# Second MLP: ScalarE casts the second group's operands, VectorE's operand work split in two, a gate low half placed behind the next step's sum, and the last blocks in another order

### What is the reference?

```python
def _moe2_ref(x, w_in, w_out):          # x 1536 x 512, w_in 512 x 2048, w_out 2048 x 512, all float32
    h = x @ w_in
    relu6 = np.clip(h + 3.0, 0.0, 6.0)
    g = h * relu6 / 6.0
    return (g @ w_out).astype(np.float32)
```

### What was edited?

The seven high halves of the second group's operands are cast by ScalarE (`upper_second`) instead of VectorE. VectorE's part of an operand is in two pieces: `sum_second` ahead of `lower_gate(k, 0)`, `lower_second` behind `lower_gate(k, 1)`. `upper_gate(k, 3)` and `lower_gate(k, 3)` move out of step k to the middle of step k + 1, behind `copy_bank` and `add_bank` of v_sum. In the last step TensorE takes the gate blocks in the order 1, 2 and then 0 and 3 interleaved by row tile.

```diff
--- before.py
+++ after.py
@@ -341,7 +341,7 @@
 
         def block_used(k, q):
 
-            return 4 * k + q + 1
+            return 4 * k + 1 + ((1, 2, 0, 3).index(q) if k == STEPS - 1 else q)
 
         def row_complete(engine, g, t):
 
@@ -359,6 +359,23 @@
 
             at = SEQ * g + HALF * half
             return y_raw[:, 2 * c:2 * c + 2, at:at + HALF]
+
+        y_early, y_late = (y_raw[:, 0:2, HALF * n:HALF * (n + 1)] for n in range(2))
+        second_from = ((T1, y_early, quadrant(1, 0, 1), quadrant(1, 0, 0)),
+                       (T3, quadrant(1, 0, 1), quadrant(1, 1, 1), quadrant(1, 0, 1)),
+                       (T2, y_late, quadrant(1, 1, 1), y_early),
+                       (T4, y_early, quadrant(1, 1, 0), y_late),
+                       (B11, quadrant(1, 0, 0), None, None),
+                       (B21, quadrant(1, 1, 0), None, None),
+                       (B22, quadrant(1, 1, 1), None, None))
+
+        def second_operands(k):
+
+            return {6: (5, 6)}.get(k, (k - 1,) if 1 <= k < 6 else ())
+
+        def left_over(k):
+
+            return () if k == 0 else (2, 3) if k == 1 else (3,)
 
         block = ctx.enter_context(nc.Block())
 
@@ -812,6 +829,15 @@
                 after(act, stored[t], 16 * g)
                 nc.scalar.activation(y_out[t][:, :], rows_ps[t][:, :], ACT.Copy).then_inc(row_copied[1], 1)
 
+            def upper_second(n):
+
+                o, src, *_ = second_from[n]
+                if n == 0:
+                    act.wait_ge(first_xb, 7)
+                if n < 4:
+                    act.wait_ge(second_sums, n + 1)
+                nc.scalar.activation(xb_hi[1][:, o, :, :], src, ACT.Copy).then_inc(second_xb_hi, 1)
+
             def gates(k):
 
                 if k >= 1:
@@ -824,9 +850,8 @@
                 copy_bank(k, v_sum, 1, 4, 1)
                 if 1 <= k < STEPS - 1:
                     upper_in(k + 1)
-                if k == 1:
-                    upper_gate(k - 1, 2)
-                    upper_gate(k - 1, 3)
+                for q in left_over(k):
+                    upper_gate(k - 1, q)
                 relu(k, 1, v_sum)
                 relu(k, 3, h_ps[0][:, 0:HALF])
                 relu(k, 2, u_sum[1])
@@ -835,13 +860,14 @@
                     return
                 upper_gate(k, 0)
                 upper_out(k)
+                for n in second_operands(k):
+                    upper_second(n)
                 upper_gate(k, 1)
                 upper_gate(k, 2)
                 if k == FPAIRS:
                     copy_row(0, 3)
                     copy_row(0, 5)
                     copy_row(0, 1)
-                upper_gate(k, 3)
 
 
             take_turned(NTILE - 4)
@@ -878,6 +904,7 @@
             copy_bank(0, u_sum[1], 0, 3, 2)
             for k in range(STEPS):
                 gates(k)
+            upper_gate(STEPS - 1, 3)
             for t in (3, 5, 1):
                 copy_row(1, t)
             t = COPIED[-1]
@@ -1086,26 +1113,20 @@
                 after(dve, stored[t], 16 * g)
                 nc.vector.tensor_copy(y_out[t][:, :], rows_ps[t][:, :]).then_inc(row_copied[0], 1)
 
-            early, late = (y_raw[:, 0:2, HALF * n:HALF * (n + 1)] for n in range(2))
-
-            def second_operand(n):
-
-                o, src, a, b = ((T1, early, quadrant(1, 0, 1), quadrant(1, 0, 0)),
-                                (T3, quadrant(1, 0, 1), quadrant(1, 1, 1), quadrant(1, 0, 1)),
-                                (T2, late, quadrant(1, 1, 1), early),
-                                (T4, early, quadrant(1, 1, 0), late),
-                                (B11, quadrant(1, 0, 0), None, None),
-                                (B21, quadrant(1, 1, 0), None, None),
-                                (B22, quadrant(1, 1, 1), None, None))[n]
+            def sum_second(n):
+
+                o, src, a, b = second_from[n]
                 if n == 0:
                     dve.wait_ge(first_xb, 7)
                     dve.wait_ge(y_kept, KEPT)
                     dve.wait_ge(y_free, KT * (CHUNKS + 1) - KEPT)
-                after(dve, second_xb, n)
                 if a is not None:
+                    after(dve, second_xb, n)
                     nc.vector.tensor_tensor(src, a, b, ALU.subtract).then_inc(second_sums, 1)
-                    dve.wait_ge(second_sums, n + 1)
-                nc.vector.tensor_copy(xb_hi[1][:, o, :, :], src).then_inc(second_xb_hi, 1)
+
+            def lower_second(n):
+
+                o, src, *_ = second_from[n]
                 dve.wait_ge(second_xb_hi, n + 1)
                 nc.vector.tensor_tensor(xb_lo[1][:, o, :, :], src, xb_hi[1][:, o, :, :].bitcast(F32), ALU.subtract)\
                     .then_inc(second_xb, 1)
@@ -1125,9 +1146,8 @@
                     lower_gate(k, 0)
                     keep_y(1)
                 add_bank(k, v_sum, 0, 5, 3)
-                if k == 1:
-                    lower_gate(k - 1, 2)
-                    lower_gate(k - 1, 3)
+                for q in left_over(k):
+                    lower_gate(k - 1, q)
                 relu6_product(k, 1, v_sum)
                 add_bank(k, u_sum[1], 1, 6, 2)
                 relu6_product(k, 3, h_ps[0][:, 0:HALF])
@@ -1135,19 +1155,16 @@
                 if k == 0:
                     lower_gate(k, 1)
                     return
-                if k < FPAIRS - 1:
-                    second_operand(k - 1)
+                for n in second_operands(k):
+                    sum_second(n)
                 lower_gate(k, 0)
-                if k == FPAIRS - 2:
-                    second_operand(k)
                 lower_gate(k, 1)
+                for n in second_operands(k):
+                    lower_second(n)
                 lower_gate(k, 2)
                 if k == FPAIRS:
-                    copy_row(0, 4)
-                    copy_row(0, 0)
-                lower_gate(k, 3)
-                if k == FPAIRS:
-                    copy_row(0, 2)
+                    for t in (4, 0, 2):
+                        copy_row(0, t)
 
             dve.wait_ge(act_setup, 1)
             invert(NTILE - 1, NTILE - 1)
@@ -1177,6 +1194,7 @@
             lower_g(CHUNKS * FT - 1, 1)
             for k in range(STEPS):
                 gates(k)
+            lower_gate(STEPS - 1, 3)
             for t in (4, 0, 2):
                 copy_row(1, t)
 
@@ -1423,15 +1441,18 @@
             chunk(CHUNKS - 1, last=True)
             for p in range(3, 7):
                 multiply(0, p)
-            for k in range(STEPS):
+            for k in range(STEPS - 1):
                 if k == 0:
                     weigh_gate(k, 0)
-                if k + 1 < STEPS:
-                    for p in range(7):
-                        multiply(k + 1, p)
-                for q in range(4):
-                    if k or q:
-                        weigh_gate(k, q)
+                for p in range(7):
+                    multiply(k + 1, p)
+                for q in range(1 if k == 0 else 0, 4):
+                    weigh_gate(k, q)
+            weigh_gate(STEPS - 1, 1)
+            weigh_gate(STEPS - 1, 2)
+            for i in range(GROUP):
+                weigh_gate(STEPS - 1, 0, (i,))
+                weigh_gate(STEPS - 1, 3, (i,))
 
 
 _INS = ["q", "k", "v", "proj", "moe_w_in", "moe_w_out", "moe_a", "moe_b", "moe2_w_in", "moe2_w_out"]
```

### Where does the old version spend its time?

The page is one execution under the profiler, slowest core; times in us unless marked ns, Lnnn a source line. Parts: engine busy times, 40 slices in busy tenths (PEclk is TensorE's granted clock), DMA queues, the critical chain, the costliest instruction groups (busy, mean ns, idle before and its releaser), DMA issues.

```text
span 758.1 us, 11379 instructions
## 1 busy us (share of the span) xinstructions
PE 738.5 (97%) x3820; PEld 595.1 (78%) x3820; DVE 583.3 (77%) x979; ACT 494.3 (65%) x869; POOL 350.6 (46%) x322
## 2 busy tenths in 40 slices
PE   8999999999999999999999999997999989999997
PEld 4676666667667888888888888896888979889996
DVE  7977878778767888888888888866887866666562
ACT  6877678677767888776677767654544446555552
POOL 3544454555422544000003453645776766777641
PEclk9999999999999999999999999998999999999999
DMA  7554544533202332000000100101221214122102
GB/s 190 123 154 122 141 106 130 142 102 76 66 1 56 84 111 56 1 0 0 0 0 0 57 1 0 56 28 57 66 74 55 84 57 138 57 73 93 58 29 84
DMA packets 45506, 51.71 MB, mean 68 GB/s; under 512 B 4416, under 2 KB 31760, under 8 KB 45456
## 3 DMA queue, kind: packets, MB, share of 16 engines
q1 hardware_dynamic: 45136, 50.54, 23.8%
q10 hardware_dynamic: 320, 0.53, 0.3%
HBM read 35.00 MB, written 3.15 MB: 50 GB/s over the span
## 4 chain that ended last, share of the span: by engine, by line
PE 86%; DVE 9%; issue 2%; ACT 2%; DMA 1%; SPq 0%; ACTq 0%; DVEq 0%
PE y_ps L1343 17%; PE h_ps L1392 13%; PE y_ps L1414 9%; PE o_ps L1257 9%; PE t_ps L1239 8%; PE h_ps L1273 6%; PE h_ps L1275 6%; PE h_ps L1274 6%; PE r_ps L1414 5%; PE s_ps L1229 4%; PE s_ps L1225 4%; DVE gate_lo L1079 2%; DVE probs L946 2%; DVE xb_hi L1108 1%; DVE xb_lo L1110 1%
## 5 line engine op out<-in xcount | busy, mean ns | idle before, releaser
L544 POOL TENSOR_SCALAR probs<-probs,row_inv 128x768 f32<-128x768 f32 x96 | 94.4, 985 | 106.7 <-DVE row_inv L951 106.7
L1343 PE MATMUL y_ps<-g_hi,slot 128*128 128x512 f32 x384 | 126.1, 389 | 0.0
L613 POOL TENSOR_TENSOR in_lo<-in_raw,in_hi 128x448 fp32r<-128x448 f32 x64 | 80.9, 1295 | 72.5 <-ACT in_hi L773 72.5
L946 DVE TENSOR_SCALAR_CACHE_REDUCE probs<-s_ps 128x768 f32<-128x768 f32 x96 | 91.7, 956 | 21.5 <-PE t_ps L1239 18.7
L657 ACT ACTIVATE probs<-probs,least 128x768 f32<-128x768 f32 x96 | 89.5, 932 | 4.1 <-DVE probs L946 3.3
L1239 PEld LDWEIGHTS t_ps<-ident,probs 128*128 128x128 f32 x576 | 63.2, 141 | 31.9 <-issue 23.3
L1392 PE MATMUL h_ps<-xb_hi,in_hi 128*128 128x384 f32 x224 | 77.4, 345 | 10.7 <-DVE u_sums L1066 10.7
L1079 DVE SCALAR_TENSOR_TENSOR gate_lo<-t_gate,gate_hi 128x384 fp32r<-128x384 f32 x64 | 69.5, 1108 | 20.8 <-ACT gate_hi L806 20.8
L1343 PEld LDWEIGHTS y_ps<-g_hi,slot 128*128 128x128 f32 x384 | 72.1, 188 | 15.0
L1239 PE MATMUL t_ps<-ident,probs 128*128 128x128 f32 x576 | 82.0, 278 | 0.4 <-DVE pt_first L961 0.3
L1392 PE MATMUL h_ps<-xb_hi,in_lo 128*128 128x384 f32 x224 | 77.0, 344 | 0.0
(11 more groups left out here) (128 smaller groups left out, 1796.5 us busy)
## 6 DMA issues: line engine op xcount, KB each, us to landing
in_raw<-in_moe_w_in SPq DMA_DIRECT2D x32, 256.0 KB, 3.0
out_raw<-in_moe_w_out SPq DMA_DIRECT2D x16, 512.0 KB, 3.3
w_raw<-in_moe_w_in SPq DMA_DIRECT2D x16, 256.0 KB, 2.7
w_raw<-in_moe_w_out SPq DMA_DIRECT2D x16, 256.0 KB, 2.8
raw<-in_q SPq DMA_DIRECT2D x16, 192.0 KB, 3.3
v_nat<-in_v SPq DMA_DIRECT2D x16, 192.0 KB, 3.2
raw<-in_k SPq DMA_DIRECT2D x15, 192.0 KB, 3.4
k_main<-q_main SPq DMA_DIRECT2D x15, 192.0 KB, 2.6
```

What stands on the lines that cost most here:

```text
L544: nc.gpsimd.tensor_scalar(probs[j % 4][:, :], probs[j % 4][:, :], row_inv[:, r:r + 1], 1.0, ALU.mult, ALU.mult).then_inc(normed, 1)
L946: nc.vector.tensor_scalar(probs[r][:, :], s_ps[j % 2][:, 0:SEQ], MASKED, None, ALU.min, ALU.min, accum_out=least[:, r:r + 1]).then_inc(cla ...
L1343: last = mm(y_ps[d][:, :], still, moving, start=(f == 0 and a == 0), stop=(f == FT - 1 and a == 2))
```

### How fast was the old version?

| | |
|---|---|
| median of 3 executions | 760.12 us (760.05 to 761.55) |
| profiled execution, its own time | 759.87 us |
| span in the profile, mean granted clock | 758.1 us, 0.993 |
| TensorE matmul busy | 738.5 us (97%) |
| VectorE busy | 583.3 us (77%) |
| ScalarE busy | 494.3 us (65%) |
| GpSimd busy | 350.6 us (46%) |

### What was predicted before the run?

VectorE, not TensorE, was taken to set the pace in steps 1 to 6; 14.4 us excess less 3.1 left takes about 11 off 760.1, giving 749. Likeliest 749.5 us, 746.5 to 753.5 with 8 chances in 10.

### What happened to the run time?

The kernel now needs 1.3% less time.

| | before | after |
|---|---|---|
| median of 4 executions | 760.09 us | 749.88 us (749.04 to 750.49) |
| ratio after to before, 95% interval | | 0.9865 (0.9844 to 0.9887) |
| profiled execution, its own time | 759.87 us | 750.49 us |
| span in the profile, mean granted clock | 758.1 us, 0.993 | 748.8 us, 0.997 |

The account below looks back on a forecast made before the run.

Parts of the forecast that it names:

- VectorE's late sum: Steps 1 to 6: TensorE waits 10.7 us for VectorE's sum into u_sums, late because VectorE first works through other instructions.
- Where the time is: Steps 1 to 6 take 107.35 us where six undisturbed steps take 93.0; the excess is 14.4 us.
- The clock loss: From 520 to 538 us the granted clock is 0.81 after TensorE's waits, 3.4 us, expected to go with the long waits.
- The cast is worth 1.4 us in a step with an operand sum: Taking the 1.53 us cast off VectorE cuts a cycle with an operand sum from 17.6 to about 16.2 us.
- The moved low half is worth nothing within a step: The gate low half put behind the next step's sum, about 1.0 us, is counted as kept in VectorE's cycle.
- What is left over: Excess remaining in the six steps: 0.8 us in step 1, 0.7 each in 2 to 4, 0.2 in 6; 3.1 in all.
- The last blocks count 0: The last blocks end in the same row, copy and store as before, so their new order counts 0.
- The way to a slower kernel: Gate high halves held back and 1.1 us delay in 15 later steps add 16 us: 765 us; slower by over 0.2%: 0.03.

### Why was the prediction right, and which of its steps were not?

The forecast was 749.5 us, and 749.88 was measured, 10.2 us less than before. The mechanism, VectorE's late sum, was right; that the number is so close is in part luck, since two of its terms were wrong in opposite directions. The main cause of the gain is this: in the six steps that make the second group's operands, VectorE reached the sum that TensorE waits for too late, because its instructions ran beside a busy GpSimd. The change takes one such instruction, the cast, off VectorE, and moves another, a gate low half, to the next step, which shifts the operand sum of two steps into a gap of GpSimd. TensorE's waits for the sum fell from 10.7 to 3.4 us, with them part of the stretches at the lower clock went, and the six steps fell from 107.35 to 97.49 us, all of the gain. With GpSimd's weight low halves left out and VectorE's work untouched, the old kernel took 747.8 us, 11.7 us less, and four of the six steps took TensorE's 15.5 us. So without the overlap VectorE's whole list fits beside TensorE's work; with it, a shorter list helps as well, as the casts' move shows.

- **Where the time is.** The prediction took the 14.4 us that six steps last beyond 6 x 15.5 us as what can be won. That held: from step 7 to the end both kernels take 149.4 us, and of the 14.4 us 9.9 are gone.
- **The clock loss: the right size, one place missed.** The prediction named 3.4 us, in step 2. A second stretch lay in step 5, which took 17.01 us at a granted clock of 0.90 and takes 15.38 at 1.00. The two steps together gave 3.0 of the 9.9 us; the other 6.9 came in the four steps that end with a wait for VectorE's sum.
- **The cast is worth 1.4 us in a step with an operand sum: too much.** With the casts moved to ScalarE alone, VectorE's operand work in one piece or in two, the kernel took 753.5 and 753.1 us, 7.2 and 7.6 us less than before, and step 4 was 1.0 us shorter (17.55 to 16.55 and 16.57), not 1.4. The price of the cast, 1.53 us, is mostly waiting for GpSimd (0.56 us with GpSimd quiet). Taken out, part of that time comes back in the instructions behind it: with the operand work in two pieces the four gate low halves went from 4.12 to 5.31 us.
- **The moved low half is worth nothing within a step: wrong.** Alone it made the kernel 4.0 us faster (756.6 us). A step with an operand sum became 0.5 us shorter (17.55 to 17.02), though VectorE pays 1.4 us for it in the middle of the step and saves 1.0 before the next sum, since the operand sum, shifted, found a gap of GpSimd and took 0.94 us instead of 1.90; step 1 became 1.0 us shorter, because its own last low half left it and nothing new came in; and step 5 became 1.4 us shorter, with the clock at 1.00 instead of 0.90.
- **The sum.** In steps 3 and 4 these two errors cancel, which is luck: 1.0 and 0.5 us a step give the 1.5 that the prediction had at 1.4, and the changed kernel's steps 3 and 4 took 16.14 and 16.02 us where 16.2 was forecast. Over the kernel the two do not add up: 7.6 and 4.0 us are 11.6, the whole change brought 10.2. Step 5 counts twice in that sum: the casts' move alone brought it to 15.39 us, the low half's alone to 15.60, both together to 15.38, and there TensorE holds it.
- **What is left over.** 3.1 us were forecast, 4.5 measured. Step 1 (0.7), steps 3 and 4 (0.6, 0.5) and step 5 (none) came as forecast. Step 2 kept 1.5 us instead of 0.7, and not for the reason given, VectorE's list of instructions: no wait for VectorE's sum ends step 2, in either kernel. "The clock loss should go with the long waits" held in step 5 and only in part in step 2, as TensorE still waits 2.0 us at the end of step 1 and the granted clock is 0.90 in step 2. Step 6, with two operands, kept 1.3 us instead of 0.2; its two low halves of an operand take 2.90 us on VectorE, and a wait of 1.38 us for ScalarE's gate high half, behind two casts there, stands before them.
- **The last blocks count 0: right.** Put back into the old order they gave 749.5 us.
- **The way to a slower kernel** was a delay of 1.1 us in each of 15 steps. VectorE does pay about 1.4 us in the middle of a step that makes an operand (4.05 us between two sums where it was 2.60), but step 7 takes 15.40 us after and 15.37 before: there TensorE sets the step's length, and no delay shows.

The Trainium skill, "SBUF — State Buffer", section "Who interferes with whom", says that VectorE and GpSimd share one pair of SBUF ports as an exclusive lock: an instruction of VectorE with both inputs in SBUF, while GpSimd's reads SBUF, or a copy or cast in a two-port mode, waits out a whole GpSimd instruction that began first, and one with at most one SBUF input outside those modes does not. The trace agrees. Beside the same GpSimd work the ReLU product with an input in SBUF and one in PSUM keeps its 0.54 us, and the one with two SBUF inputs goes to 1.40 us, against 0.56 in the kernel with GpSimd quiet; these are step 4's in the kernel before, followed by GpSimd's work in that time:

```profile
562.12 0.54 DVE L1071 SCALAR_TENSOR_TENSOR t_gate<-t_gate,h_ps 128x384 f32<-128x384 f32 x1
562.88 1.40 DVE L1071 SCALAR_TENSOR_TENSOR t_gate<-t_gate,u_sums 128x384 f32<-128x384 f32 x1 [0.22 <-ACT t_gate L799]
```

```profile
560.15 5.13 POOL L613 TENSOR_TENSOR in_lo<-in_raw,in_hi 128x448 fp32r<-128x448 f32 x4 [4.45 <-ACT in_hi L773]
```

By the same section ScalarE never waits for another engine's port, which would put the cast outside the contention there. In the changed kernel it takes 0.83 to 0.85 us on ScalarE beside a working GpSimd. No run has it on ScalarE beside a quiet one.

Still open: how much of the 4.5 us left would go with GpSimd's work placed elsewhere in the changed kernel, which was not tried, and why the clock fell behind some of TensorE's waits and not behind others of the same length.

### What carries over to other kernels?

An instruction's duration beside a busy neighbour is not its price: look for the same instruction where the neighbour is idle (here 0.56 us against 1.53) before counting what its removal brings, and expect part of the time to come back in the instructions behind it: here 1.53 us removed brought 1.0. Where VectorE holds up TensorE while GpSimd works, look for both remedies: work moved from VectorE to ScalarE (7.6 us here) and less work on GpSimd at that time (up to 11.7 us, measured with that work left out). A wait that is filled by the neighbour's work, such as 0.92 us for ScalarE's cast, may cost nothing. A change in order can gain or lose by where an instruction falls among the neighbour's, so read the durations anew after each change before adding up single effects.

### What did the runs show of the hardware?

- With the casts on ScalarE, two orders of VectorE's work took the same 8.40 us between the operand sum and the next sum: the operand's low half right behind the sum, with a wait of 0.92 us for the cast, or behind two gate low halves, without a wait. GpSimd's own six low halves of the weights took 9.1 and 8.7 us there.
- Waits of TensorE of 2.0 us and less were followed by the lower clock. In the changed kernel, around the start of step 2, TensorE's rows are:

```profile
516.27 0.34 PE L1410 MATMUL h_ps<-xb_hi,in_lo 128*128 128x384 f32 x1
518.62 0.44 PE L1410 MATMUL h_ps<-xb_hi,in_hi 128*128 128x384 f32 x1 [2.01 <-DVE u_sums L1093]
...
519.56 0.52 PE L1410 MATMUL h_ps<-xb_lo,in_hi 128*128 128x384 f32 x1
519.88 0.52 PE L1410 MATMUL h_ps<-xb_hi,in_lo 128*128 128x384 f32 x1
```

  The products then start 0.32 us apart, 384 columns at 1.2 GHz, where they start about 0.17 us apart at the granted clock of 1.00, 2.4 GHz. The old kernel with GpSimd's low halves left out shows the same after its one wait of 2.4 us: 0.90 in the step behind it.

- The length of the wait alone does not tell whether the clock falls. These two waits in the kernel before are equally long; the step behind the first had a granted clock of 1.00, the step behind the second 0.90, and behind the wait of 2.25 us at the end of step 6 it was 1.00.

```profile
556.64 0.45 PE L1392 MATMUL h_ps<-xb_hi,in_hi 128*128 128x384 f32 x1 [1.75 <-DVE u_sums L1066]
...
574.19 0.45 PE L1392 MATMUL h_ps<-xb_hi,in_hi 128*128 128x384 f32 x1 [1.76 <-DVE u_sums L1066]
```
